# Attention with a narrower first score tile, and keys multiplied only with the queries that see them

## The diff under test

Score tile 0 is computed over its own 128 columns. In the product with V, block b of keys takes only the queries from the block's first key on: in group 0 block 1 takes 128 columns in place of 256; in group 1 block 3 takes 192 and block 4 takes 64 in place of 320. All other products, the number of instructions, the semaphores and the other engines' work stay.

```diff
@@ scores
                 if t < FULL:
-                    n = max(WIDTH[t], 256)
+                    n = WIDTH[t]
                     o = ps[:, S_BANK + t % 3, 0:n]
                     nc.tensor.matmul(o, qs, qkt[:, r, 1, 0:n], start=True, stop=False)
                     nc.tensor.matmul(o, qs, qkt[:, r, 2, 0:n], start=False, stop=False)
@@ products
                 for b in range(keys):
+                    q0 = max(0, b * P - g * QA)
                     for a in range(2):
-                        last = nc.tensor.matmul(ps[:, O_BANK + g, 0:cols], v2[:, c % 4, b, :],
-                                                parts[a][:, b, :], start=b == 0 and a == 0,
+                        last = nc.tensor.matmul(ps[:, O_BANK + g, q0:cols], v2[:, c % 4, b, :],
+                                                parts[a][:, b, q0:cols], start=b == 0 and a == 0,
                                                 stop=b == keys - 1 and a == 1)
```

## What the kernel has to compute

```python
def _attn_ref(q, k, v, f):
    B, H, S, D = q.shape                       # 4, 8, 576, 64
    scores = 1.0 / np.sqrt(D) * np.matmul(q, k.transpose(0, 1, 3, 2))
    cum = np.cumsum(np.log(np.clip(f, 0.0001, 1.0)), axis=-1)
    decay = cum[:, :, :, None] - cum[:, :, None, :]
    causal = np.triu(np.ones((S, S), dtype=bool), k=1)
    scores = np.where(causal, -1000000000.0, scores + decay)
    scores = scores - np.max(scores, axis=-1, keepdims=True)
    attn = np.exp(scores)
    attn = attn / (np.sum(attn, axis=-1, keepdims=True) + 1e-09)
    return np.matmul(attn, v).astype(np.float32)

# x: attention's output as 2304 x 512
x = (1 / (1 + np.exp(-(x @ w_gate))) * (x @ w_val)) @ w_out      # 512 -> 1536 -> 512
h = x @ w_in                                                     # 512 -> 2048
out = np.where(h > 0, h, np.exp(np.minimum(h, 0)) - 1) @ w2_out  # 2048 -> 512
```

## Where the time went without the edit

| | |
|---|---|
| time, median of 3 | 1117.82 us (lowest 1116.06) |
| span of the profiled execution | 1115.9 us |
| TensorE (PE) busy | 1099.6 us, 99% |
| VectorE (DVE) busy | 541.4 us, 49% |
| ScalarE (ACT) busy | 428.3 us, 38% |
| GpSimd (POOL) busy | 215.9 us, 19% |
| share of PE in the chain that ended last | 97% |

### Its profile

One profiled execution on the slowest core, in us unless ns is written; L12 is line 12 of the kernel. 1 busy time (PEld: TensorE's weight loads), 2 busy tenths in 40 slices (PEclk: granted clock), 3 DMA queues, 4 the chain that ended last, 5 costly groups with the idle time before them and its releaser, 6 DMA issues.

```text
span 1115.9 us, 18776 instructions
## 1 busy us (share of the span) xinstructions
PE 1099.6 (99%) x6560; PEld 1029.4 (92%) x6560; DVE 541.4 (49%) x1312; ACT 428.3 (38%) x1087; POOL 215.9 (19%) x361
## 2 busy tenths in 40 slices
PE   6999999999999999999999999999999999999998
PEld 5888888889999999999999999999999999999997
DVE  7888888896852212122122256553433334343333
ACT  5999999983212212112122121232323223232222
POOL 6677777784001001001010000000000000000000
PEclk9999999999999999999999999999999999999999
DMA  6455555566432002020020034300101010010000
GB/s 157 123 142 135 130 138 136 140 178 188 127 95 85 1 10 76 1 87 1 1 85 1 1 113 132 115 19 1 57 1 57 1 41 16 0 56 0 29 1 29
DMA packets 107741, 75.46 MB, mean 68 GB/s; under 512 B 60768, under 2 KB 93536, under 8 KB 107680
## 3 DMA queue, kind: packets, MB, share of 16 engines
q1 hardware_dynamic: 107680, 74.62, 23.6%
HBM read 55.65 MB, written 18.95 MB: 67 GB/s over the span
## 4 chain that ended last, share of the span: by engine, by line
PE 97%; DVE 1%; SPq 1%; issue 1%; ACT 0%; DMA 0%; POOL 0%; DVEq 0%
PE ps L1133 20%; PE ps L1135 19%; PE ps L1134 19%; PE ps L1205 18%; PE ps L1060 6%; PE ps L1044 5%; PE ps L998 3%; PE ps L1019 2%; PE ps L1020 2%; PE ps L1001 1%; PE ps L1021 1%; PE ps L1027 1%; PE ps L1028 1%; SPq L326 0%; PE ps L1029 0%
## 5 line engine op out<-in xcount | busy, mean ns | idle before, releaser
L1205 PE MATMUL ps<-weights,hid 128*128 128x512 f32 x864 | 213.5, 391 | 0.7 <-DVE hid L767 0.7
L1205 PEld LDWEIGHTS ps<-weights,hid 128*128 128x128 f32 x864 | 160.7, 188 | 28.9 <-DVE hid L767 1.1
L1133 PE MATMUL ps<-acts_odd,weights 128*128 128x384 f32 x480 | 161.6, 337 | 0.8 <-issue 0.8
L1134 PE MATMUL ps<-acts_odd,weights 128*128 128x384 f32 x480 | 161.5, 336 | 0.0
L1133 PE MATMUL ps<-acts,weights 128*128 128x384 f32 x480 | 161.0, 335 | 0.4 <-DVE acts L767 0.4
L1135 PE MATMUL ps<-acts_odd,weights 128*128 128x384 f32 x480 | 161.4, 336 | 0.0
L1135 PE MATMUL ps<-acts,weights 128*128 128x384 f32 x480 | 161.0, 335 | 0.0
L1134 PE MATMUL ps<-acts,weights 128*128 128x384 f32 x480 | 160.7, 335 | 0.0
L916 DVE TENSOR_TENSOR probs<-ps,probs 128x384 f32<-128x384 f32 x72 | 40.1, 557 | 245.4 <-PE ps L1135 245.4
L767 DVE TENSOR_TENSOR hid<-probs,hid 128x384 fp32r<-128x384 f32 x168 | 94.1, 560 | 97.5 <-ACT hid L727 55.7
L933 DVE TENSOR_SCALAR probs<-probs 128x384 f32<-128x384 f32 x96 | 34.5, 360 | 179.6 <-ACT probs L725 179.6
(11 more groups left out here) (88 smaller groups left out, 1864.7 us busy)
## 6 DMA issues: line engine op xcount, KB each, us to landing
late<-cum_scratch SPq DMA_DIRECT2D x32, 288.0 KB, 3.4
x_scratch<-late SPq DMA_DIRECT2D x64, 144.0 KB, 2.4
stage<-in_moe_w_out_dram SPq DMA_DIRECT2D x28, 256.0 KB, 3.4
xraw<-x_scratch SPq DMA_DIRECT2D x6, 768.0 KB, 5.4
y_scratch<-probs SPq DMA_DIRECT2D x6, 768.0 KB, 4.2
xraw<-y_scratch SPq DMA_DIRECT2D x6, 768.0 KB, 5.5
raw<-in_q_dram SPq DMA_DIRECT2D x32, 128.0 KB, 2.4
raw<-in_k_dram SPq DMA_DIRECT2D x32, 128.0 KB, 2.5
```

The source lines that it names most:

```text
L1133: nc.tensor.matmul(o, w(0), x(0), start=start, stop=False)
L1134: nc.tensor.matmul(o, w(0), x(1), start=False, stop=False)
L1205: last = nc.tensor.matmul(o, hid[:, r, a, m * P:(m + 1) * P], weights[:, at:at + DM], start=u == 0 and a + w_lo == 0, stop=u == U2 - 1 and ...
```

## A guess before measuring

TensorE was taken to bound the attention loop. Per step score tile 0 +0.21, block 1 +0.18, block 3 +0.37 and block 4 -0.05 gave +0.71 us, times 32 = +23 us: 1140.5 us, range 1127 to 1152.

## Timing with the edit

New time over old: 0.9941, so faster.

| | before | after |
|---|---|---|
| time, median | 1118.2 us (lowest 1116.06) | 1111.87 us (1109.4 to 1112.15) |
| span of the profiled execution | 1115.9 us | 1109.9 us |

The ratio is 0.9941, 95% interval 0.9926 to 0.9956: the change makes the kernel 0.6% faster, 6.6 us by the ratio and 6.0 between the two profiled executions. The median of before is over four executions (1116.06, 1117.82, 1118.59 and a slow one of 1198.64, which the ratio leaves out). Forecast were 1140.5 us and a range of 1127 to 1152.

The account below looks back on a forecast made before the run.

Parts of the forecast that it names:

- four passes below 256 columns: Attention loop: float32r matmuls narrower than 256 columns lose the single-pass rate and take four passes, +0.71 us a step, +23 us.
- bare streaming: Attention loop: the four-pass widths priced by streaming time only, without about 0.012 us on top of each matmul, +20 us.
- The price: Narrow float32r matmuls in the attention loop: 0.225 us at 128 columns, 0.332 at 192, 0.12 at 64.
- The bound: Attention loop: TensorE sets the pace, busy for all 7.56 us of a step; ScalarE has 6.92, VectorE 6.60.
- The other case: Attention loop: narrow products keep the single pass at about 0.085 to 0.11 us each, saving 0.34 us a step: 1107 us.
- its floor: Narrow products in the attention loop can't go below the 0.084 us of a transpose.

## Looking back

### Why the prediction was wrong

**The main cause.** The change saves 0.28 us in each of the 32 steps of the attention loop (7.564 to 7.287 us), because narrow float32r matmuls keep the single pass, and it saves no more than that because the matmul behind each narrow one then waits for its own weight load. In the trace after, a 128-column product behind a wide one is over in 61 ns and a 192-column one in 90, close to one column a cycle (53 and 80 ns). The matmul behind a narrow one starts about 0.11 us after it, whatever the width. With 64 weight columns loaded in place of 128 for the products with V, and nothing changed in what was streamed, that spacing fell to 59 ns and the step from 7.29 to 7.08 us.

**The step that failed: four passes below 256 columns.** The prediction took it as likelier that narrow float32r products lose their rate and cost 0.12 to 0.33 us each, +0.71 us a step and +23 us in all. No row bore on it. The measured step is 0.28 us shorter, and all four kernels with narrow float32r matmuls ended below the kernel before (1117.96 us, the median of 17 more executions): 1111.87 us with the whole change, 1114.08 with the products alone narrowed, 1116.97 with the score tile alone, 1106.27 with the whole change and half the weights loaded. The time did stay within 2%, to which the prediction gave a chance of 0.5, but by a gain and not by the loss that its sum gave, so that doesn't bear out the mechanism. (The +20 us that the prediction gives for bare streaming sets bare streaming after against measured times before; bare on both sides, its widths give +24.)

The price was about right for another type: with the six narrow products with V declared plain float32 the kernel took 1135.91 us, a 192-column product 0.326 us and a 128-column one 0.22; only the 64-column one, priced at 0.12, took 0.22. The Trainium skill, FP8 and Floating Point Precision, TensorE Precision Notes, names four passes for true FP32; the float32 run agrees with it at 192 columns (0.326 us measured, 0.320 for four passes). At the same widths float32r products stream in one pass, so here the type made the difference and not the width.

**The bound was read right.** The prediction held that TensorE sets the pace of the loop. In a step of 7.29 us after, it is busy for all 7.29, and ScalarE with 6.75 still doesn't bind. Had ScalarE bound, halving TensorE's loads would have given nothing; it gave 5.6 us.

**The other case was close, but its floor was too low.** The prediction priced the case that the single pass holds at a saving of 0.34 us a step and 1107 us, with 0.084 us, what a float32r transpose takes, as its lowest cost of a matmul. For the products it is about 0.11, and the cost shows at the matmul behind the narrowed one, which the prediction left as it was: the 384-column score product behind group 0 grew from 175 to 227 ns. It also took 0.133 us as the cost of a narrowed product of group 0, a mean that the load exposed behind the mask raises (171 ns for the first); the two that were narrowed took 0.12. The Trainium skill, TensorE: Matmul & The Clock Gate, LDWEIGHTS, has a load take the number of weight columns over 1.2, in nanoseconds: 107 for 128 and 53 for 64, as an estimate. The spacings of the products agree, with 110 to 113 and 59 ns. The twelve operand transposes don't: each has a load of 128 four-byte columns in the trace as well, and they follow each other at 82 to 88 ns. Why their loads take less no run here shows, so 0.11 us is the price for these products and not for every load of 128 columns.

Where the load floor leaves the gain, by part:

- the four last products of group 1 and the transpose behind them: 4 x 147 + 109 = 697 ns before, 90 + 110 + 54 + 113 + 161 = 528 after, so 0.17 us saved. Streaming alone would have given 0.32 (768 columns at 2.4 GHz).
- the two narrowed products of group 0 and the score product behind them: 118 + 120 + 175 = 413, then 61 + 113 + 227 = 401, so 0.01 us saved of 0.11. 256 columns stream in 0.107 us, so they had just covered the next load.
- score tile 0 with the mask behind it: 119 + 117 + 73 = 309, then 61 + 112 + 72 = 245, so 0.06 us saved of 0.11. It does better because the mask product behind it loads bfloat16 and ends only 72 ns later, so its 128 columns are loaded within about 72 ns.

Together that is 0.24 us; run apart, the products alone saved 0.18 us a step (7.39) and the score tile alone 0.07 (7.50). The 0.03 that is missing to 0.28 lies in good part in the twelve operand transposes (1.01 us before and with the score tile alone, 1.02 with the products alone, 0.99 after), and its cause stays open.

**From 8.9 us in the loop to 6 in the time.** 32 x 0.277 would be 8.9 us, and the two profiled executions lie 6.0 apart. In them the chain that ended last (start, us, engine, line, instructions) shows where the rest went. The first full run of group 1 products, before and then after:

```profile
30.65 1.47 PE ps L1060 x10
```

```profile
31.27 1.25 PE ps L1061 x10
```

The loop was 0.62 us later at this point in the execution after. That is a difference of the start: the nine transposes ahead of the first products with V started 0.65 us later already (21.68 for 21.03), and with the products alone narrowed, where nothing ahead of them is changed, they started at 21.75. From there to the end of the loop the chain gains 8.0 us, so that it leaves TensorE for VectorE 7.40 us earlier (239.51 for 246.91). The same piece of VectorE's work follows only 6.91 us earlier, first before, then after:

```profile
247.10 0.54 DVE weights L767
```

```profile
240.19 0.54 DVE weights L767
```

So VectorE, which ends the attention stage, takes back 0.5 us. The hand-over to the feed-forward part, first the kernel before, then after (first, second and tenth product):

```profile
255.63 0.41 PE ps L1133
256.04 0.18 PE ps L1134
...
257.43 0.17 PE ps L1133
```

```profile
248.69 0.66 PE ps L1134
249.35 0.32 PE ps L1135
...
251.78 0.18 PE ps L1134
```

The first product starts 6.94 us earlier, the tenth only 5.65 us earlier: the products took 0.32 us each in place of 0.17. The granted clock says why (stretches of before, then of after; the columns are the stretch and its length, busy time and instructions of TensorE, its weight loads, VectorE, ScalarE and GpSimd, then the granted clock, DMA share and GB/s):

```profile
246.00:250.00 4.00, 2.58 (x17) 1.69 (x17) 3.68 (x14) 2.96 (x12) 3.72 (x6) 1.00 0.32 76
250.00:253.50 3.50, 3.50 (x15) 3.46 (x16) 3.37 (x10) 2.65 (x7) 3.42 (x3) 0.52 0.00 0
```

```profile
239.00:243.00 4.00, 2.21 (x13) 1.21 (x11) 3.69 (x13) 2.87 (x11) 3.63 (x6) 1.00 0.33 76
246.50:249.00 2.50, 0.84 (x5) 0.73 (x6) 2.47 (x5) 2.47 (x6) 2.42 (x4) 0.82 0.11 27
248.10:251.50 3.40, 2.81 (x9) 2.84 (x10) 1.97 (x5) 1.60 (x5) 3.40 (x7) 0.50 0.69 179
```

In both kernels TensorE is idle for part of the end of attention, waiting for VectorE, and behind that the clock is at 1.2 GHz (0.52 and 0.50) for a while. Before, that stretch lay under VectorE's work, where the chain runs through VectorE and it cost nothing. After, it lay over the first nine products, which are on the chain, and cost 1.3 us. From the tenth product, 5.65 us earlier, to the end at 6.0, the last heads' products and a little else add the rest.

The slow stretch isn't bound to the change: in the execution with the products alone narrowed, the first nine went at full clock and the tenth began 4.1 us earlier than before, as the first did; with the score tile alone narrowed it fell on the chain again and took back 1.27 of 1.50 us. Nor does idling alone bring it: with half the weights loaded at full widths TensorE was busy for 4.66 of 7.50 us there and the clock stayed at 1.00. What decides it, no run here shows. Executions of one kernel with a lower mean clock are about 2 us longer: of the four executions after, the one with the highest mean granted clock (0.998) took 1109.4 us, the others (0.996 and 0.997) 1111.73 to 1112.15.

### What to carry to other kernels

In this kernel a product in a dense stream costs the larger of its own streaming and the load of the next one's weights, here 0.11 us for 128 float32r columns. That is the streaming time of about 256 columns at 2.4 GHz, so cutting moving columns pays down to there and little below, unless the next load is shorter (fewer weight columns, or bfloat16). Price a cut together with the matmul behind it, since the saving shows in one row and the exposed load in the next. And where the profile has no row for the regime that a change enters, don't let a guessed penalty carry the point forecast.

### What was not expected of the hardware

- Float32r products of 64, 128 and 192 columns stream in one pass: 61 and 90 ns for 128 and 192 behind a wide one, and 31 ns for 64 once half the weights are loaded (53, 80 and 27 at one column a cycle).
- A load of 64 weight columns spaces narrow products by 59 ns, one of 128 by 107 to 113 (but operand transposes, with 128 columns loaded, by 82 to 88), and a load is exposed also behind a short matmul of another kind (the first product behind the mask: 171 ns, 121 with half the load).
- A plain float32 product ran as two matmuls with a load each, so at 64 columns it took 0.22 us, twice what four passes stream in.
